# Locality-hashed attention with a two-layer feed-forward pair: hash in four products, uneven column splits of scores and values, work moved between ScalarE, VectorE and GpSimd

### What does this kernel compute?

```python
# 16 heads (2 x 8), 768 tokens, head size 64, 6 hash bits
q_bucket = bits(q @ proj > 0); k_bucket = bits(k @ proj > 0)
scores = where(q_bucket[:, None] == k_bucket[None, :], (q @ k.T) / 8, -1e9)
attn = exp(scores - max(scores)); attn = attn / (sum(attn) + 1e-9)
x = attn @ v                       # gathered to 1536 tokens x 512
x = (s * relu(x @ w_in) ** 2 + b) @ w_out          # 512 -> 2048 -> 512
h = x @ w_in2
out = (h * clip(h + 3, 0, 6) / 6) @ w_out2
```

### What was edited?

The hash of heads 1 to 15 is made in 4 matmuls: for either half of the tokens, one of the high part by a tile that holds proj's high columns and, 64 rows further on, its low columns, and one of the low part by a tile with the high columns alone. So the low part of the sum comes out in rows of its own. ScalarE copies those rows, negated; VectorE compares the high rows with them; GpSimd turns the result into weights. GpSimd makes the wide tiles at the start. The scores of a tile are made in blocks of 512 and 256 columns, the value products for four tiles (512 columns) and then two (260). The second block of values is copied by VectorE, the high part of the normalised tokens is made by GpSimd for the first six pairs of heads.

```diff
 # hash
-                    for w, a in ((0, hi), (1, hi), (0, lo)):
-                        m = mm(out_acc[:, 0:HALF], proj_at(w, c), a[h % 2][:, cols], start=n == 0, stop=n == 5)
+                    for w, a in ((proj_both, hi), (proj_high, lo)):
+                        m = mm(out_acc[:, 0:HALF], window(w, c), a[h % 2][:, cols], start=n == 0, stop=n == 3)
...
+            def hash_low(h):                                   # ScalarE
+                act.wait_ge(z_ready, h + 2)
+                sc.activation(z_low, out_acc[HD:HD + ZR2, 0:HALF], ACT.Copy, scale=-1.0).then_inc(z_low_done, 1)
...
             def hash_bits(h):                                  # VectorE
-                dve.wait_ge(z_ready, h + 2)
+                dve.wait_ge(z_low_done, h)
...
-                vec.tensor_scalar(bits[:], out_acc[0:ZR2, 0:HALF], threshold[0:ZR2], weight[0:ZR2],
-                                  ALU.is_gt, ALU.mult).then_inc(bits_done, 1)
+                vec.scalar_tensor_tensor(z_bit, out_acc[0:ZR2, 0:HALF], 1.0, z_low, ALU.mult, ALU.is_gt
+                                         ).then_inc(z_bit_done, 1)
...
+            def weigh_bits(h):                                 # GpSimd
+                pool.wait_ge(z_bit_done, h)
...
+                g.tensor_scalar(bits[:], z_bit, bit_scale[0:ZR2], bit_shift[0:ZR2], ALU.mult, ALU.add
+                                ).then_inc(bits_done, 1)
...
 # ScalarE's loop over the tiles
+                if i == 2:
+                    hash_low(1)
+                if t == 5 and h + 2 < NH:
+                    hash_low(h + 2)
                 if i < NU:
                     exponential(i)
...
-                if t == 4 and h:
-                    read_products(h - 1, 1)
...
-                if t == 5 and h % 2 == 0 and 4 <= h:
-                    x_high((h - 4) // 2)
...
 # VectorE's loop
                 if i < NU:
                     row_max(i)
+                if t == 4 and h and i < NU:
+                    read_second_tiles(h - 1)
+                if i == 0:
+                    first_head_bits(1, 0)
+                if i == 1:
+                    weights_of_bits()                          # 16 small memsets
...
 # GpSimd's loop
                 if t == 0 and h % 2 and h >= 5:
+                    x_high((h - 5) // 2)
                     x_low((h - 5) // 2)
...
+                if t == 1 and h and h + 1 < NH:
+                    weigh_bits(h + 1)
...
 # scores
-                for c in range(2):
-                    keys = slice(c * HALF, (c + 1) * HALF)
...
+                for lo_key, hi_key in ((0, HALF), (HALF, BLK), (BLK, SEQ)) if u == 0 else ((0, BLK), (BLK, SEQ)):
+                    keys = slice(lo_key, hi_key)
...
 # values
-                        moving = turned[:].rearrange("p (t j) n -> p t j n", j=QT)[:, 3 * c:3 * c + 3, j]
-                        m = mm(out_acc[:, 0:OW // 2].rearrange("p (t n) -> p t n", n=BW), v_two[h % 2][:, j], moving,
+                        tiles = turned[:].rearrange("p (t j) n -> p t j n", j=QT)
+                        moving = tiles[:, QA:QT, j] if c else tiles[:, 0:QA, j, 0:P]
+                        m = mm(products_at(c), v_two[h % 2][:, j], moving,
                                start=j == 0 and n == 0, stop=j == QT - 1 and n == 1)
...
 # start of GpSimd, for the wide tiles of proj
+            for to in (proj_both, proj_high):
+                g.tensor_scalar(to[:, KROW:KROW + 4 * BITS], proj_four[:], 1.0, 1.0, ALU.mult, ALU.mult
+                                ).then_inc(wide_done, 1)
+            pool.wait_ge(wide_done, 2)
+            g.tensor_tensor(proj_both[:, KROW + HD:KROW + HD + 4 * BITS], proj_four[:],
+                            words(proj_high[:, KROW:KROW + 4 * BITS]), ALU.subtract).then_inc(wide_done, 1)
```

More of the change, by code:

```diff
@@ L28 @@
 ZR = KROW + 2 * BITS
-ZR2 = HD + ZR
+ZR2 = KROW + 4 * BITS
+ZW = KROW + P
 XR = HD + 2 * BITS
@@ L35 @@
 OW = QT * BW
+QA = 4
 LAG = 1
@@ L48, in words @@
     return ap.bitcast(F32)
-def halves(ap):
-    return ap.rearrange("p (c n) -> p c n", c=2)
 def groups_of(u):
@@ L124, in build @@
         proj_sign = sb("proj_sign", [P, ZR])
-        proj_w = sb("proj_w", [P, 2, HD + P], F32R)
-        threshold = sb("threshold", [P, 1])
-        weight = sb("weight", [P, 1])
+        proj_w = sb("proj_w", [P, 2, P], F32R)
+        proj_four = sb("proj_four", [P, 4 * BITS])
+        proj_both, proj_high = sb("proj_both", [P, ZW], F32R), sb("proj_high", [P, ZW], F32R)
+        threshold = sb("threshold", [ZR, 1])
+        weight = sb("weight", [ZR, 1])
+        bit_scale, bit_shift = sb("bit_scale", [HD, 1]), sb("bit_shift", [HD, 1])
+        z_low, z_bit = act_raw[0][0:ZR2, 0:HALF], act_raw[1][0:ZR2, 0:HALF]
         s_col, b_col = sb("s_col", [P, 1]), sb("b_col", [P, 1])
@@ L146, in build @@
         first_parts, pool_parts = sem("first_parts"), sem("pool_parts")
-        z_ready, bits_done = sem("z_ready"), sem("bits_done")
+        z_ready, z_low_done, z_bit_done, bits_done = sem("z_ready"), sem("z_low_done"), sem("z_bit_done"), sem("bits_done")
+        four_blank, four_loaded, wide_done, weigh_done = sem("four_blank"), sem("four_loaded"), sem("wide_done"), sem("weigh_done")
         parts_placed, bits_placed = sems(2, "parts_placed"), sems(2, "bits_placed")
@@ L155, in build @@
         pv_ready = sem("pv_ready")
+        gaps_blank = sem("gaps_blank")
         ones_done, c0_read, c1_read = sem("ones_done"), sem("c0_read"), sem("c1_read")
@@ L188, in all_bits_placed, with window @@
             return (h // 2 + h % 2) * 64
-        def proj_at(w, c):
-            return proj_w[:, w, HD:HD + P] if c == 0 else proj_w[:, w, 0:P]
+        def window(tile, c):
+            return tile[:, KROW:KROW + P] if c == 0 else tile[:, 0:P]
         def first_hash_at(c):
@@ L197, in scores_at, with products_at, tiles_of @@
         def scores_at(u):
-            return ring[u % 2][:, :, 0:HALF]
+            return ring[u % 2][:].rearrange("p c n -> p (c n)")[:, 0:SEQ]
+        def products_at(c):
+            if c == 0:
+                return out_acc[:].rearrange("p (t n) -> p t n", n=P)
+            return out_acc[:, 0:(QT - QA) * BW].rearrange("p (t n) -> p t n", n=BW)
+        def tiles_of(ap):
+            return ap[:].rearrange("r (t p) -> r t p", p=BW)
         def turned_at(n):
@@ L246, in place_bits @@
                     for c in range(2):
-                        at = c * HD + side * KROW
+                        at = c * KROW + side * 2 * BITS
                         sp.dma_start(words(x[rows, side, c * HALF:(c + 1) * HALF]), words(bits[at:at + 2 * BITS])
@@ L265, in bring_together @@
                 pair = h // 2
+                if h == 0:
+                    sp.wait_ge(gaps_blank, 3)
                 if h % 2 == 0:
@@ L304, in _ @@
             sp.dma_start(b_col[:], b.partition_broadcast(P)).then_inc(sb_loaded, 16)
+            sp.wait_ge(four_blank, 1)
+            for rows, col in ((slice(0, HD), 0), (slice(HD, P), 2 * BITS)):
+                to = proj_four[rows, col:col + 2 * BITS].rearrange("p (a n) -> p a n", a=2)
+                sp.dma_start(to, proj).then_inc(four_loaded, 16)
             load_raw(2)
@@ L414, in mean_of_values @@
                 rows = inv_rows[:].rearrange("r w (p t) -> r w t p", t=QT)
-                g.tensor_scalar(to, rows[:, 1], even[pair % 2][:, P:P + 1], 1.0, ALU.mult, ALU.mult
-                                ).then_inc(mean_done, 1)
+                g.tensor_scalar(to, rows[:, 1], even[pair % 2][:, QA * BW + P:QA * BW + P + 1], 1.0,
+                                ALU.mult, ALU.mult).then_inc(mean_done, 1)
             def add_mean(pair):
@@ L423, in add_mean, with x_high @@
                 g.tensor_tensor(sums, sums, means, ALU.add).then_inc(whole_done, 1)
+            def weigh_bits(h):
+                pool.wait_ge(z_bit_done, h)
+                if h >= 2:
+                    pool.wait_ge(bits_placed[(h - 1) % 2], all_bits_placed(h - 1))
+                g.tensor_scalar(bits[:], z_bit, bit_scale[0:ZR2], bit_shift[0:ZR2], ALU.mult, ALU.add
+                                ).then_inc(bits_done, 1)
+            def x_high(pair):
+                pool.wait_ge(whole_done, pair + 1)
+                whole = even[pair % 2][:].rearrange("r (t p) -> r t p", p=BW)[:, :, 0:P]
+                g.tensor_scalar(x_hi[:, pair_cols(pair)].rearrange("r (t p) -> r t p", p=P), whole, 1.0, 1.0,
+                                ALU.mult, ALU.mult).then_inc(x_hi_done, 1)
             def x_low(pair):
@@ L454, in _ @@
             g.tensor_scalar(hi[0][:, later], raw[0][:, later], q_scale[:], 1.0, ALU.mult, ALU.mult).then_inc(hi_done, 1)
+            g.tensor_scalar(y_qk[0][0:HD, 0], raw[0][0:HD], q_scale[0:HD], 1.0, ALU.mult, ALU.mult
+                            ).then_inc(pool_parts, 1)
             g.memset(words(pt_hi[:, :, P:BW]), 1.0).then_inc(ones_done, 1)
             g.memset(words(pt_lo[:, :, P:BW]), 0.0).then_inc(ones_done, 1)
+            for to in (*even, odd):
```

(105 more changed lines are left out.)

### Where does the old version spend its time?

One profiled execution on the slowest core, in us unless ns is written; L12 is line 12 of the kernel. 1 busy time (PEld: TensorE's weight loads), 2 busy tenths in 40 slices (PEclk: granted clock), 3 DMA queues, 4 the chain that ended last, 5 costly groups with the idle time before them and its releaser, 6 DMA issues.

```text
span 756.9 us, 10794 instructions
## 1 busy us (share of the span) xinstructions
PE 749.0 (99%) x3758; PEld 647.4 (86%) x3758; DVE 354.0 (47%) x509; ACT 427.1 (56%) x786; POOL 417.7 (55%) x386
## 2 busy tenths in 40 slices
PE   7999999999999999999999999999999999999998
PEld 6999999999988888888888888888888888888886
DVE  6888888888874353433234323242223222232222
ACT  6888888888884444544445444454444444454443
POOL 6339768868745786454545454444444444445452
PEclk9999999999999999999999999999999999999999
DMA  6677877788742633323233333343335333343321
GB/s 169 171 176 176 210 178 181 188 182 198 192 114 71 165 104 89 106 91 106 86 109 84 110 85 110 85 104 93 101 94 152 99 99 97 97 154 95 101 70 55
DMA packets 50821, 93.61 MB, mean 124 GB/s; under 512 B 11392, under 2 KB 14416, under 8 KB 50768
## 3 DMA queue, kind: packets, MB, share of 16 engines
q1 hardware_dynamic: 50608, 92.93, 45.8%
q10 hardware_dynamic: 160, 0.01, 0.0%
HBM read 66.07 MB, written 3.24 MB: 92 GB/s over the span
## 4 chain that ended last, share of the span: by engine, by line
PE 97%; DVE 1%; ACT 0%; DMA 0%; issue 0%; POOL 0%; ACTq 0%; DVEq 0%; POOLq 0%
PE ring L883 35%; PE out_acc L866 9%; PE ring L905 9%; PE trans L905 9%; PE trans L847 9%; PE ring L907 8%; PE trans L907 8%; PE ring L835 4%; PE ring L836 4%; PE out_acc L813 2%; DMA proj_raw<-in_proj 0%; DVE neg_max L673 0%; DVE pt_lo L683 0%; DVE lo L720 0%; ACT probs L537 0%
## 5 line engine op out<-in xcount | busy, mean ns | idle before, releaser
L440 POOL TENSOR_TENSOR wo_lo<-w_raw,wo_hi 128x512 fp32r<-128x512 f32 x96 | 126.0, 1312 | 254.4 <-ACT wo_hi L573 254.3
L883 PE MATMUL ring<-x_hi,wi_hi 128*128 128x512 f32 x384 | 149.5, 389 | 0.0
L883 PE MATMUL ring<-x_lo,wi_hi 128*128 128x512 f32 x384 | 149.4, 389 | 0.0
L883 PE MATMUL ring<-x_hi,wi_lo 128*128 128x512 f32 x384 | 149.4, 389 | 0.0
L580 ACT ACTIVATE act_raw<-ring 128x512 f32<-128x512 f32 x96 | 57.4, 598 | 134.7 <-PE ring L883 134.7
L435 POOL TENSOR_TENSOR wi_lo<-w_raw,wi_hi 128x512 fp32r<-128x512 f32 x96 | 124.4, 1296 | 3.5 <-ACT wi_hi L567 3.5
L751 DVE SCALAR_TENSOR_TENSOR act_raw<-act_raw,ring 128x512 f32<-128x512 f32 x48 | 33.0, 688 | 156.3 <-ACT act_raw L580 156.3
L748 DVE SCALAR_TENSOR_TENSOR act_raw<-act_raw,s_col 128x512 f32<-128x512 f32 x48 | 44.6, 930 | 131.4 <-ACT act_raw L580 131.4
L673 DVE TENSOR_REDUCE neg_max<-ring 128x1 f32<-128x768 f32 x96 | 91.4, 953 | 21.3 <-PE ring L836 18.7
L683 DVE TENSOR_TENSOR pt_lo<-trans,pt_hi 128x512 fp32r<-128x512 f32 x144 | 94.5, 684 | 12.9 <-ACT pt_hi L545 11.7
L537 ACT ACTIVATE probs<-ring,neg_max 128x768 f32<-128x768 f32 x96 | 87.2, 909 | 20.3 <-DVE neg_max L673 20.3
(11 more groups left out here) (123 smaller groups left out, 1325.1 us busy)
## 6 DMA issues: line engine op xcount, KB each, us to landing
w_raw<-in_w_in SPq DMA_DIRECT2D x96, 256.0 KB, 2.7
w_raw<-in_w_out SPq DMA_DIRECT2D x96, 256.0 KB, 2.5
raw<-in_qk SPq DMA_DIRECT2D x16, 384.0 KB, 3.4
inv_rows<-inv_dram SPq DMA_DIRECT2D x16, 384.0 KB, 4.3
v_raw<-in_v SPq DMA_DIRECT2D x16, 192.0 KB, 4.0
x_qk<-act_hi SPq DMA_DIRECT2D x16, 192.0 KB, 4.1
y_qk<-act_hi SPq DMA_DIRECT2D x16, 192.0 KB, 4.6
y_qk<-act_lo SPq DMA_DIRECT2D x16, 192.0 KB, 4.8
```

The lines of the kernel that those rows point to most:

```text
L440: g.tensor_tensor(wo_lo[u % 2][:], w_raw[:, (2 * u + 1) % RW], words(wo_hi[u % 2][:]), ALU.subtract).then_inc(wo_lo_done, 1)
L883: m = mm(hid[u % 2], a[u % 2][:, w], c[:, x], start=n == 0, stop=n == 3 * KT - 1)
```

### How long did it take before?

| | |
|---|---|
| time, median of 3 | 758.46 us |
| the profiled execution | 758.58 us, of which the span is 756.9 us |
| TensorE (PE) busy in the span | 749.0 us (99%) |
| granted TensorE clock | 1.00 in all stretches |
| 60 to 120 us (heads): PE, VectorE, ScalarE, GpSimd busy | 60.00, 51.74, 48.95, 47.74 us |
| 280 to 320 us (feed-forward): the same | 40.00, 14.92, 19.05, 25.50 us |
| chain of work that ended last | PE 97%, VectorE 1%, the rest 0% each |
| hash matmuls in it | 2% |

### What happened to the run time?

The kernel now needs 0.59% more time.

The changed kernel took 763.09 us (median of 6 runs, 762.71 to 763.78) against 758.63 us for the kernel before: ratio 1.0059, 95% interval 1.0049 to 1.0069. It is 4.5 us slower; 754.5 us had been forecast, 758.0 at most.

The account below looks back on a forecast made before the run. TensorE was taken to bound the heads. From 758.5 us, 7.9 saved (hash 5.2, values 2.7) and 4.0 given back (stall 3.5, start up to 0.5) gave 754.6; predicted 754.5 us, between 750.3 and 758.0.

Parts of the forecast that it names:

- The hash: In 15 heads, two fewer hash matmuls of 0.173 us each on TensorE save 5.2 us.
- The stall behind the hash: Transposes wait for the last tile's exponential, behind ScalarE's copy: 0.2 to 0.3 us a head, 3.5 us in all.
- Values: Value matmul pairs of 512 and 260 columns cost 0.349 instead of 0.363 us: 2.7 us saved in 16 heads.
- Scores: Score matmuls in the new blocks cost 0.347 for 0.346 us: nothing saved.
- The start: At the kernel's start, where VectorE gets 16 memsets, up to 0.5 us more.
- The way to a slower kernel: GpSimd late in every second head, VectorE delaying transposes: 1 us a head, 762 us; slower given 0.10.

### Why was the prediction wrong?

The forecast was 754.5 us, from 7.9 us saved and 4.0 us given back; measured were 763.09 us against 758.63. The main cause is one wait. ScalarE's new copy of the hash's low rows (0.49 us) stands in front of the exponential of a head's last tile, and TensorE waits for that exponential with six transposes: eight transposes take 1.40 us where they took 0.79. With that copy left out for heads 2 to 15 alone the kernel took 758.0 us, 5.05 us less, more than the whole loss. With 0.36 us of spare matmuls put in front of those transposes in 14 heads, 5 us of TensorE work, it took 763.15 us: unchanged.

- **The hash, 5.2 us to be saved: right as work, lost as time.** Four matmuls take 0.70 us, six took 1.04. But that stretch covered the maximum and the exponential of the last tile. In the kernel before TensorE had work for 2.18 us from the hash's start (101.26) to the transposes (103.44), and for about 0.2 us more in the two that can go ahead; the exponential ended 2.09 us after the same point (102.45 + 0.90 - 101.26), and the transposes follow an exponential's end by some 0.14 us (106.54 to 106.68 in the changed kernel). So 2.23 us of chain stood under 2.38 us of work, an estimated 0.15 us of slack, and a shorter hash could give back little more. The kernel with the copy left out and all splits even, where the hash is the only matmul work taken out, bears it out: a head takes 13.60 us against 13.69, 0.09 us for 0.34 us of matmuls, and the eight transposes still wait 0.22 us.
- **The stall behind the hash, 0.2 to 0.3 us a head and 3.5 us in all: this is the step that failed.** The mechanism was the one named, but the wait is 0.61 us, 8.5 us in 14 heads. The sum let the exponential end 2.24 us after the hash's start (near 103.5, from 101.26) and the transposes follow at once. It ended 2.47 us after it (105.64 + 0.90 - 104.07), and the six transposes began 0.14 us later still, a step that the sum left out. Of the 0.23 us, 0.15 are ScalarE's lateness. I let the copy begin when the hash had ended, but ScalarE was converting two groups of transposes until 105.12 us, and the copy went behind them. It was late because the change also shortened the step before: there six value matmuls of 260 columns take 0.74 us in place of 1.09, so scores and hash come sooner and ScalarE does not. With the values in three tiles and three again, and nothing else undone, the copy waits for the hash, the exponential begins 1.42 instead of 1.57 us after the hash's start, the wait is 0.45 us, and the time is 760.0 us. I added up the split's columns and did not ask what its steps cover.
- **Values, 2.7 us to be saved: mis-sized, it is 1.1 us.** A matmul of 512 columns takes 1.41/6 = 0.235 us here, not the 0.225 of the feed-forward nets; one of 260 takes 0.123, as estimated. The pair costs 0.358 against 0.363 before. On the mean of twelve heads the four steps take 4.38 us with the small gaps behind the narrow ones. In the kernel before it was 4.45, of which 0.12 was one wait; with even splits of the values in the new kernel 4.32. So against even steps the uneven split saves no work.
- **Scores, nothing to be saved: right.** 0.79 us for a tile in 512 and 256 columns, 0.78 in two blocks of 384.
- **The start, up to 0.5 us: mis-sized, it is 1.7 us between the two traces** by the hash of head 3. VectorE's conversion of proj took 1.14 us instead of 0.19, ending as GpSimd's moved instructions end. With GpSimd's order restored it took 0.19, and that trace is 0.8 us ahead of the changed kernel's at the nets; the medians are 762.53 and 763.09 us, and their runs touch. Head 1's scores then wait 1.03 us instead of 0.57 for the hash bits, which have two more engines on their way. Another part of the 1.7 us, an estimated 0.6 to 1 us, is no work of the change but TensorE's half pace until 9.6 us in that trace: the trace with all splits even, which had the full pace there, reaches the hash of head 3 at 33.70 us, against 34.51 in the changed kernel (of which 0.26 may be the splits) and 34.80 with the values alone even.
- **The way to a slower kernel, GpSimd late in every second head: not what happened.** GpSimd is busy for 50.6 of 60 us instead of 47.7, and in the heads no wait of TensorE names it. The 762 us that were given for this way are near the measured time by luck.

Set together, by the traces and per head: the hash gives 0.35 us and the value steps 0.07, the wait takes 0.61, and 0.03 lie in small gaps: 0.22 us longer. Twelve heads of that are 2.6 us, the start adds 1.7, the passage to the nets 0.2. The forecast missed the difference between the kernels by 8.4 us: 5.0 in the stall, 1.6 in the values, 1.2 at the start, the rest in small gaps.

The costs are not additive. Without the copy the kernel took 758.0 us, with all splits even 758.8, with both 757.7. Both act through the same wait: 0.61 us in the changed kernel, 0.20 without the copy, 0.44 with even splits, 0.22 with both. What is left holds the head at 13.5 to 13.6 us; by the traces it is the maximum and the exponential of the tiles around a head's end, and not TensorE's columns. What order of ScalarE's and VectorE's work would let TensorE bound the heads again was not tried, and neither was the move of ScalarE's other work to VectorE and GpSimd by itself.

### What carries over to other kernels?

Work that fills the bounding engine while a dependent chain runs is cover. Before taking it out, measure the chain from the last producer to the first consumer and compare it with what is left on the engine: here 2.23 us of chain stood under 2.38 us of work, and 0.34 us less work was worth 0.09 us a head with the new copy left out and the splits even. Then ask of each helper instruction that is added what it stands in front of in its engine's order, and whether that engine is free when its input is ready; ScalarE's idle share of 18% in the heads said nothing about that moment. Two edits that each recover the whole loss may be two ways into one wait: run them together before adding them.

### What did the runs show of the hardware?

- A small VectorE conversion between two tiles in the on-chip memory (128x44) went from 0.19 to 1.14 us while GpSimd ran. It was issued when a GpSimd instruction of 0.90 us had begun and ended at 5.77 us, as GpSimd's run of instructions ended (5.73 by its records). The Trainium skill, "SBUF — State Buffer", section "Who interferes with whom", says that VectorE in a two-port mode and GpSimd take a shared pair of ports in turn, and that the second to issue is blocked until the first has finished. The trace of the changed kernel and of the run with the order restored (0.19 us) agree as to the large instruction. Here the hold lasted over a row of GpSimd instructions, not one; in six traces with this order the conversion ended within 0.05 us of the last memset. Whether a memset alone holds it up is open: with the order restored, the conversion (4.72 to 4.91 us) overlaps one (4.66 to 4.83) and is no longer for it. That the conversion was in the two-port mode no run shows.
- TensorE's pace at the very start differs between executions. All traces begin with matmuls of 512 columns 0.43 us apart (1.2 columns in a nanosecond), and all end at 0.17 to 0.18 us for 384 columns (about 2.2). In between, after the wait for the first low parts, matmuls of 384 columns start 0.32 us apart until about 9.6 us in the changed kernel's trace, until about 7.3 us in the one with GpSimd's order restored, and not at all in those of the kernel before and of the kernel with all splits even. The granted clock is given as 1.00 in the rows of before and after for these stretches. The wait ahead doesn't decide it: it was 1.32 us in the changed kernel, 0.66 in the kernel before, and 1.68 in the one with even splits. The ten runs without the copy fall into two groups, 757.1 to 757.4 and 758.0 to 758.4 us, and those with all splits even too, 758.6 to 758.8 and 759.4 to 759.9 us; the trace at the full pace is of a run of the lower one. The Trainium skill, "TensorE: Matmul & The Clock Gate", section "What's actually happening", has the same kernel begin with a varying number of slow matmuls from run to run; that the two groups of times are this was not shown. For the reader it means that gains under 1 us, such as that of GpSimd's order, are hard to read from medians of a few runs.
- Matmuls of 512 columns took 0.235 us in the value products, whose moving operand is read in four pieces of 128, and 0.225 in the nets, where it is one piece. The pieces are not shown to be the reason: those of the scores, in one piece too, took 0.236.
